# Mish feed-forward: v kept in PSUM in place of h, the low parts of the first block cut in two halves on GpSimd, and other orders on four engines

### Which function is being tuned?

```python
def _moe2_ref(x, w_in, w_out):          # x 1536 x 512, w_in 512 x 2048, w_out 2048 x 512
    h = x @ w_in
    sp = np.where(h > 20.0, h, np.log1p(np.exp(np.minimum(h, 20.0))))
    g = h * np.tanh(sp)
    return (g @ w_out).astype(np.float32)
```

### Which lines change?

v is written over h in PSUM, and g is made from there; so TensorE writes h of unit n only when g of unit n - 2 is made. For the first six units GpSimd cuts `g_lo` in two halves: the first starts when VectorE has made u of the next unit, the second when VectorE has cut `wo_lo` of the next unit (the wait of the last two units of the block is as before). In the first block ScalarE inverts before it exponentiates, and VectorE puts g of unit 0 ahead of the cut of `w_out` and of the two packs. In the later blocks TensorE does the output product before the next h, ScalarE the exponential last, and VectorE g and the copies of the output before the next unit's cap and products.

```diff
--- before.py
+++ after.py
@@ -219,7 +219,6 @@
         fe = [sb(f"fe{n}", [P, UW], at=f_at) for n in range(2)]
         fu = [sb(f"fu{n}", [P, UW], at=f_at) for n in range(2)]
         fr = [sb(f"fr{n}", [P, UW], at=f_at) for n in range(2)]
-        fv = [sb(f"fv{n}", [P, UW], at=f_at) for n in range(2)]
         assert f_at[0] <= blocks[3]
         g = [sb(f"g{n}", [P, UW], at=f_at) for n in range(2)]
         g_hi = [sb(f"g_hi{n}", [P, UW], F32R, at=f_at) for n in range(2)]
@@ -578,6 +577,17 @@
                 gp.tensor_scalar(wo_eighth(wo_hi, n), wo_eighth(wo_raw, n), 1.0, 0.0, ALU.mult, ALU.add
                                  ).then_inc(wo_hi_by_pool, 1)
 
+            def cut_low_halves(n):
+
+                pool.wait_ge(u_done, n + 2)
+                for f in range(2):
+                    if f == 1 and n + 1 < NUN:
+                        pool.wait_ge(wo_lo_cut, n + 2)
+                    half = slice(f * 512, f * 512 + 512)
+                    ins = gp.tensor_tensor(g_lo[n % 2][:, half], g[n % 2][:, half], g_hi[n % 2][:, half].bitcast(F32),
+                                           ALU.subtract)
+                ins.then_inc(g_lo_done, 1)
+
             def ff_step(j, u):
                 at = lagged(j, u, 2, NUN)
                 if at:
@@ -585,6 +595,9 @@
                     pool.wait_ge(g_hi_done, nth(t, NUN, n))
                     if again(t, n):
                         pool.wait_ge(out_done, nth(t, NUN, n - 2))
+                    if first(t):
+                        cut_low_halves(n)
+                        return
                     gp.tensor_tensor(g_lo[n % 2][:, :], g[n % 2][:, :], g_hi[n % 2][:, :].bitcast(F32), ALU.subtract
                                      ).then_inc(g_lo_done, 1)
 
@@ -737,22 +750,25 @@
 
             def ff_step(j, u):
                 if first(j) and 1 <= u < NUN:
-                    if u >= 2:
-                        cut_high(0, u - 2)
-                    exponent(0, u)
-                    if u >= HI_BY_POOL:
-                        cut_w_out_high(u)
                     if u == 1:
+                        exponent(0, 1)
                         copy_parts(2)
                         copy_parts(3)
-                    invert(0, u - 1)
-                    if u == 1:
+                        invert(0, 0)
                         copy_high(2)
                         copy_high(3)
+                        return
+                    cut_high(0, u - 2)
+                    if u == 2:
+                        exponent(0, 2)
+                    invert(0, u - 1)
+                    if u > 2:
+                        exponent(0, u)
+                    cut_w_out_high(u)
                     return
-                at = lagged(j, u, 0, NUN)
-                if at:
-                    exponent(*at)
+                if first(j):
+                    exponent(0, 0)
+                    return
                 at = lagged(j, u, 2, NUN)
                 if at:
                     cut_high(*at)
@@ -768,6 +784,9 @@
                         else:
                             act.wait_ge(out_done, nth(t, NUN, n))
                         sc.copy(stage_rows(t, o), out_psum[o]).then_inc(out_by_act, 1)
+                at = lagged(j, u, 0, NUN)
+                if at:
+                    exponent(*at)
 
             feed_forward(act, ff_step)
 
@@ -955,7 +974,7 @@
                 ve.scalar_tensor_tensor(out=fu[n % 2][:, :], in0=fe[n % 2][:, :], scalar=2.0, in1=fe[n % 2][:, :],
                                         op0=ALU.add, op1=ALU.mult).then_inc(u_done, 1)
                 dve.wait_ge(u_done, nth(t, NUN, n))
-                ve.tensor_tensor(fv[n % 2][:, :], fu[n % 2][:, :], h_psum(n % 2), ALU.mult).then_inc(v_done, 1)
+                ve.tensor_tensor(h_psum(n % 2), fu[n % 2][:, :], h_psum(n % 2), ALU.mult).then_inc(v_done, 1)
 
             def activated(t, n):
 
@@ -963,28 +982,26 @@
                 dve.wait_ge(r_done, nth(t, NUN, n))
                 if again(t, n):
                     dve.wait_ge(g_lo_done, nth(t, NUN, n - 2))
-                ve.tensor_tensor(g[n % 2][:, :], fv[n % 2][:, :], fr[n % 2][:, :], ALU.mult).then_inc(g_done, 1)
+                ve.tensor_tensor(g[n % 2][:, :], h_psum(n % 2), fr[n % 2][:, :], ALU.mult).then_inc(g_done, 1)
 
             def ff_step(j, u):
                 if first(j) and u < NUN:
                     if u == 0:
                         pack_m(0)
                         pack_m(1)
-                    else:
+                    if u > 1:
                         cut_w_out(u - 1)
                         activated(0, u - 1)
                     cap(0, u)
                     if u == 1:
+                        activated(0, 0)
+                        cut_w_out(0)
                         pack_m(2)
                         pack_m(3)
                     products(0, u)
                     if u == NUN - 1:
                         cut_w_out(u)
                     return
-                at = lagged(j, u, 0, NUN)
-                if at:
-                    cap(*at)
-                    products(*at)
                 at = lagged(j, u, 3, NUN)
                 if at and at[1] == NUN - 1:
                     t, n = at
@@ -997,6 +1014,10 @@
                 at = lagged(j, u, 1, NUN)
                 if at:
                     activated(*at)
+                at = lagged(j, u, 0, NUN)
+                if at:
+                    cap(*at)
+                    products(*at)
 
             feed_forward(dve, ff_step)
 
@@ -1301,7 +1322,7 @@
                 if first(t) and n % 2 == 0:
                     pe.wait_ge(m_packed, n // 2 + 1)
                 if again(t, n):
-                    pe.wait_ge(v_done, nth(t, NUN, n - 2))
+                    pe.wait_ge(g_done, nth(t, NUN, n - 2))
                 for f in range(2):
                     ins = mm(h_psum(n % 2)[:, f * 512:(f + 1) * 512], m_pack[:, (2 * n + f) * P:(2 * n + f + 1) * P],
                              c_cols(t), True)
@@ -1365,12 +1386,12 @@
                         make_m(2)
                         make_m(3)
                     return
+                at = lagged(j, u, 3, NUN)
+                if at:
+                    output(*at)
                 at = lagged(j, u, 0, NUN)
                 if at:
                     hidden(*at)
-                at = lagged(j, u, 3, NUN)
-                if at:
-                    output(*at)
 
             feed_forward(pe, ff_step)
```

### Where does the old version spend its time?

The page is one execution under the profiler, slowest core; times in us unless marked ns, Lnnn a source line. Parts: engine busy times, 40 slices in busy tenths (PEclk is TensorE's granted clock), DMA queues, the critical chain, the costliest instruction groups (busy, mean ns, idle before and its releaser), DMA issues.

```text
span 478.5 us, 7317 instructions
## 1 busy us (share of the span) xinstructions
PE 444.4 (93%) x2631; PEld 303.8 (63%) x2631; DVE 298.6 (62%) x510; ACT 309.2 (65%) x468; POOL 119.5 (25%) x85
## 2 busy tenths in 40 slices
PE   4579999999999999999999799879998799999997
PEld 3456667676766767666666323327766688878885
DVE  5254655656555565556663531169999998889851
ACT  3368788787887777877783111076776776677660
POOL 2050402104031040400000000014344455555551
PEclk9999999999999999999999999997999999999999
DMA  9798864789756896777628599990000020002002
GB/s 196 156 191 184 192 132 105 148 267 282 156 126 143 275 281 137 250 145 260 237 83 339 200 380 391 385 387 29 1 0 0 3 86 1 0 4 83 0 1 88
DMA packets 50944, 75.67 MB, mean 158 GB/s; under 512 B 24832, under 2 KB 27776, under 8 KB 50816
## 3 DMA queue, kind: packets, MB, share of 16 engines
q1 hardware_dynamic: 50408, 73.85, 53.7%
q10 hardware_dynamic: 504, 1.39, 1.3%
HBM read 51.45 MB, written 3.15 MB: 114 GB/s over the span
## 4 chain that ended last, share of the span: by engine, by line
PE 74%; DVE 8%; ACT 7%; DMA 6%; issue 4%; ACTq 1%; DVEq 0%; SPq 0%
PE unit L351 29%; PE o_acc L351 25%; PE unit L1080 14%; DMA w<-in_moe_w 4%; DVE g L966 2%; PE o_acc L1046 2%; ACT fr L724 2%; DVE nmax L806 1%; ACT fr L726 1%; PE unit L1152 1%; ACT fe L710 1%; PE o_acc L1108 1%; ACT wo_hi L731 1%; DMA turned<-in_q 1%; DVE fu L955 1%
## 5 line engine op out<-in xcount | busy, mean ns | idle before, releaser
L806 DVE TENSOR_REDUCE nmax<-unit 128x1 f32<-128x768 f32 x96 | 91.8, 956 | 89.4 <-PE unit L351 88.6
L623 ACT ACTIVATE probs<-unit,shift,keep 128x768 f32<-128x768 f32 x96 | 95.6, 996 | 52.7 <-DVE shift L809 52.7
L351 PE MATMUL unit<-op 128*128 128x512 f32 (+1 forms) x384 | 93.3, 366 | 4.0 <-DMA op<-bit 4.0
L588 POOL TENSOR_TENSOR g_lo<-g,g_hi 128x1024 fp32r<-128x1024 f32 x24 | 71.9, 2996 | 76.4 <-ACT g_hi L717 76.4
L1080 PEld LDWEIGHTS unit<-ident,probs 128*128 128x128 f32 x576 | 63.7, 142 | 38.8 <-ACT probs L623 23.4
L1080 PE MATMUL unit<-ident,probs 128*128 128x128 f32 x576 | 82.8, 280 | 5.0 <-ACT probs L623 4.7
L632 ACT COPY turned<-unit 128x768 f32<-128x768 f32 x96 | 76.6, 798 | 0.7 <-PE unit L1080 0.7
L351 PE MATMUL o_acc<-turned,vn 128*64 128x384 f32 x384 | 71.9, 498 | 0.0
L351 PEld LDWEIGHTS unit<-op 128*128 128x128 f32 x384 | 59.6, 193 | 13.7 <-issue 8.8
L539 POOL TENSOR_SCALAR cuts<-qk_t 128x768 fp32r<-128x768 f32 x14 | 11.7, 839 | 138.4 <-ACT qk_t L615 107.0
L351 PE MATMUL unit<-wo_hi,g_hi 128*128 128x512 f32 x96 | 39.1, 408 | 7.1 <-ACT g_hi L717 5.2
(11 more groups left out here) (143 smaller groups left out, 545.6 us busy)
## 6 DMA issues: line engine op xcount, KB each, us to landing
w<-in_moe_w SPq DMA_DIRECT2D x16, 2048.0 KB, 11.3
op<-cuts SPq DMA_DIRECT2D x31, 384.0 KB
op<-cuts SPq DMA_DIRECT2D x31, 192.0 KB
w_in_sb<-in_moe_w_in SPq DMA_DIRECT2D x4, 1024.0 KB, 14.3
wo_raw<-in_moe_w_out SPq DMA_DIRECT2D x4, 1024.0 KB, 14.5
vn<-in_v SPq DMA_DIRECT2D x8, 384.0 KB, 3.3
out_x<-stage SPq DMA_DIRECT2D x12, 256.0 KB, 2.2
qn<-in_q SPq DMA_DIRECT2D x14, 192.0 KB, 4.4
```

Of the source, the lines that this page charges most:

```text
L351: return nc.tensor.matmul(out_, lhsT, rhs, start=start, stop=stop, skip_group_check=True)
L588: gp.tensor_tensor(g_lo[n % 2][:, :], g[n % 2][:, :], g_hi[n % 2][:, :].bitcast(F32), ALU.subtract).then_inc(g_lo_done, 1)
L623: sc.activation(probs[i % 3][:, :], unit("S", i)[:, 0:S], ACT.Exp, bias=shift[:, g % 4, t:t + 1], scale=keep[:, g % 4, t:t + 1], accum_out ...
L806: ve.tensor_reduce(nm, unit("S", i)[:, 0:S], AX.X, ALU.max, negate=True).then_inc(max_done, 1)
```

### How long did it take before?

| what | value |
|---|---|
| median of 3 runs | 481.09 us (481.02 to 482.62) |
| the profiled execution's own time, and its span | 480.76 us, 478.5 us |
| busy over the span: PE, DVE, ACT, POOL | 444.4, 298.6, 309.2, 119.5 us |
| chain that ended last, by engine | PE 74%, DVE 8%, ACT 7%, DMA 6% |
| DVE `fv<-fu,unit`, 128x1024, x24 (reads PSUM and SBUF) | 29.3 us, mean 1221 ns |
| DVE `g<-fv,fr`, 128x1024, x24 (reads SBUF alone) | 40.8 us, mean 1698 ns |
| POOL `g_lo<-g,g_hi`, 128x1024, x24 | 71.9 us, mean 2996 ns |
| first output matmul of the feed-forward starts; last matmul ends | 323.44 us; 475.36 us |

### Did it help?

The edit saved 1.4% of the run time.

| what | before | changed |
|---|---|---|
| median (runs) | 481.05 us (6) | 474.04 us, 472.80 to 475.74 (6) |
| ratio of the runs, 95% interval | | 0.9855 (0.9831 to 0.9879) |
| profiled execution, its span | 480.76 us, 478.5 us | 475.74 us, 472.7 us |
| DVE busy; mean of g; of v | 298.6 us; 1698 ns; 1221 ns | 283.5 us; 1219 ns; 1228 ns |

The account below looks back on a forecast made before the run. TensorE was taken as full from about 385 us, VectorE as pacing the first block. Gains of 2.0 + 2.3 + 1.2 = 5.5 us plus up to 0.5 us gave about 6 us: 475.1 us, range 472.8 to 478.6 us.

Parts of the forecast that it names:

- VectorE's period and what shortens it: First block: GpSimd's halves beside v and g, both reading PSUM, cut VectorE's period from 6.41 to 5.46 us, some 5.8 with overlap.
- VectorE alone sets the pace: First block: VectorE sets the pace, one cut of wo_lo following the last by 6.41 us, 0.54 us more than TensorE needs.
- the waits at the end of the block go by the new orders of the later blocks: End of first block and passage into the second: TensorE's 2.3 us for v and most of 2.0 us for output copies go.
- 2.3 us for v: End of the first block: TensorE's wait for v, 2.3 us, goes.
- 1.2 us for the output copies: Passages between blocks: of TensorE's 2.0 us of waits for the output copies, 1.2 us go.
- 0.4 us at each passage: Two passages: a copy and its handover outlast the two matmuls of h, so 0.4 us of waiting stay at each.
- h's stricter wait costs nothing: h waits for g rather than v, but g is done about five microseconds before TensorE gets there.
- 2.0 us for g_hi: First block: of TensorE's 5.2 us of waits for g_hi, 3.2 us ahead of the first output product stay, 2.0 us go.
- the earlier first output product: Start of first block: first output product starts up to 0.5 us earlier, since g of unit 0 no longer follows a cut.

### Why was the prediction right, and which of its steps were not?

**Main cause of the measured outcome.** The kernel became 7.0 us faster (481.05 to 474.04 us), for the larger part because VectorE and GpSimd no longer hold each other up in the first block. VectorE's period there fell from 6.41 to 5.74 us, below the 5.9 us that TensorE needs for a unit, so TensorE is full from the second unit's output on and waits little at the passage into the second block. From the first output product of block one to that of block two it took 51.41 instead of 58.53 us, with two matmuls fewer (0.45 us). With GpSimd's cut whole again the period was 6.36 us and the kernel took 478.70 us, so 4.0 us (by the ratios to the kernel before) to 4.7 us (by the medians) of the 7.0 were lost; with v back in SBUF the period was 6.65 us and it took 481.55 us, so all were lost. In both, some 3 us of the loss in the profiled execution arise at the passage, where the backlog of the first block lengthens TensorE's wait for the output copies from 1.3 to 2.9 us and its clock falls behind that.

The other 2 to 3 us do not need the halves: with the whole cut and ScalarE's old order together the kernel still took 478.98 us, ratio 0.9948 (0.9915 to 0.9981). They come with v in PSUM, the order of unit 0 and the new orders of the later blocks. The last alone brought nothing (481.82 us), and the order of unit 0 shows as 0.45 us ahead of the first output product (13.50 to 13.05 us, as forecast). Which of the three brings the rest, no run separates.

**Right: VectorE's period and what shortens it.** The prediction took 0.95 us off the cut of w_out and expected some 5.8 us with what the halves still overlap; 5.74 us were measured. The cut took 1.38 us instead of 2.17, since the first half ends 0.3 us after its start, and the cap 0.87 us instead of 0.69, since the second half reaches into it. That v and g escape GpSimd by reading PSUM holds as well: v took 1228 ns, and with v in PSUM and the old orders of the later blocks a g that started inside GpSimd's cut took 1.23 us, where g from SBUF took 2.15. The fall of g's mean from 1698 to 1219 ns does not show it, though. With v back in SBUF and the new orders g took 1221 ns, because these orders start it behind GpSimd's cut; in the first block it had taken 1.2 us already.

**Wrong: VectorE alone sets the pace.** In the kernel before, ScalarE closes a loop of the same length, g_hi, exponential, cut of w_out, logarithm, exponential and then g again:

```profile
355.78 1.23 DVE L966 TENSOR_TENSOR g<-fv,fr 128x1024 f32<-128x1024 f32 x1
...
361.04 1.06 ACT L726 ACTIVATE fr<-fr 128x1024 f32<-128x1024 f32 x1
...
362.19 1.23 DVE L966 TENSOR_TENSOR g<-fv,fr 128x1024 f32<-128x1024 f32 x1
```

From the g that starts at 355.78 us its r ends at 362.10 us, and the next g starts at 362.19 us, while VectorE's own work ends at 362.20 us. Four kernels show how the two hang together, all with v in PSUM and the new orders of the later blocks: neither the halves nor ScalarE's new order 478.98 us; ScalarE's order alone 478.70 us; the halves alone 482.3 to 486.8 us; both 474.04 us. Each alone gives nothing or costs. The halves make g_lo late, and through TensorE's low products and h this reaches ScalarE, which in its old order makes r last and so held VectorE back by up to 1.8 us in a unit. The prediction never priced ScalarE's new order, and the gain needs it.

**Wrong in its reason: the waits at the end of the block go by the new orders of the later blocks.** The prediction counted 2.3 us for v and 1.2 us for the output copies. With these orders alone in the kernel before, the time was 481.82 us, ratio 1.0011 (0.9990 to 1.0031). The 2.3 us for v were gone, but the first wait for the copies grew from 1.6 to 2.9 us, and in the profiled execution the matmuls behind it took 2.8 us longer. So those waits are mostly the arrears of the slow first block, collected by an operation that TensorE comes to later. The wait for the copies bears this out: in the five kernels with the new orders in the later blocks and a first-block period of 6.4 to 6.9 us it was 2.87 to 2.89 us, and in the one with 5.74 us it was 1.32 us. It was forecast as 0.4 us at each passage and measured 1.3 and 0.3 us: ScalarE's copies still stand behind the two steps of an inversion.

**Right only together with the orders: h's stricter wait costs nothing.** In the changed kernel g of the unit concerned ends at 382.62 us and h starts at 387.15 us, 4.5 us of slack. With the later blocks' old orders and the same wait the kernel took 493.45 us, 19 us more: TensorE waited 14.9 us for g, of which 2.3 us are in the changed kernel too, and each unit took 6.2 to 6.3 us. So these orders bring no time by themselves, but they are what makes keeping v in h's place affordable.

**The size, partly luck.** Forecast 6 us, measured 7.0 us. The sum did not come out by its own terms. Of the idle times that it used (2.0 us for g_hi, 2.3 us for v and 1.2 of the 2.0 us for the copies) the first two went, the copies gave 0.4 us, and a new wait of 1.3 us for the first g_lo, which was not foreseen, came on top; that is 3.4 us instead of 5.5, and some 3.8 us with the earlier first output product. The total fits because the list shows less than what is lost: the modelled end of the last matmul hides part of each gap, 0.39 us against a distance of 0.226 us. Before, the middle stretch took 11.1 us more than the 47.5 us of its 210 matmuls, of which the list showed 6.0; after, it took 4.4 us more than its 208, of which the list showed 2.6. The lower clock at the start of this stretch takes 2.8 us of the first and 1.1 us of the second. That difference did not add to the gain, since the new wait for g_lo stands in the same place: from the first output product to h of unit 3 it took 8.26 us before and 8.22 us after the change. The gain lies behind that, in the shorter period.

### What carries over to other kernels?

When VectorE sets the pace, look at which of its operations end a fixed time after GpSimd's: those wait for it whole. Put GpSimd's work, cut to their length, beside operations with an operand in PSUM, and pace it by their semaphores; where there is slack, an order that starts the VectorE operation behind GpSimd's does the same. Before counting a wait at the end of a stage as something that a new order removes, ask whether it is only the arrears of a slower period before it; and look for a second engine whose loop is as long as the first one's.

### What did the runs show of the hardware?

- VectorE and GpSimd hold each other up in both directions, and the times are as if the later one waited for the other's end. The cut of w_out, 1.22 us alone, ended 1.08 us behind GpSimd's end whether it had been issued 1.08 us (2.16 us long) or 0.30 us (1.38 us long) ahead of it. With v in SBUF the half of g_lo, issued 0.16 us after g, took 2.20 us instead of 1.30, and the cap behind it 1.78 us instead of 0.87. The operation of VectorE that lost time was not g, beside which the half was placed, but the one behind it.
- An operation of VectorE with one operand in PSUM did not lose time beside GpSimd: g took 1.23 us inside a cut of 3.24 us, and from SBUF 2.15 us inside one of 3.23 us.
- TensorE's granted clock fell after an idle time of some 2.9 us at the passage in four kernels: over four microseconds it was 0.63 with GpSimd's cut whole, 0.62 with the whole cut and ScalarE's old order, 0.78 with v in SBUF and 0.50 with the orders of the later blocks alone. In the last one the 24 matmuls behind the wait took 8.40 us instead of 5.58, so a wait of 2.9 us cost 5.7 us. In a fifth kernel, with ScalarE's old order and the halves, the wait was 2.88 us, and the matmuls took 388.77 - 383.16 = 5.61 us at a clock of 1.00. Shorter waits differed as well: after 1.32 us at the passage of the changed kernel the clock stayed at 1.00, but with the whole cut and ScalarE's old order, behind waits of 1.36 and 0.35 us in the first block, it was 0.64 over 332 to 336 us. The Trainium skill, "TensorE: Matmul & The Clock Gate", section "HAM oscillation — how this bites in real kernels", tells of a kernel whose waits between bursts of matmuls, somewhat longer than these, put the array back to half its rate each time; the runs here agree for four of the five waits of 2.9 us.
